# Weight tiles of the first 512 tokens requested three places ahead of their rounding instead of two

**Trace summary.** How to read it: one execution, slowest core, us unless ns; L and a number is a source line. 1 busy time by engine, 2 the same in 40 slices (tenths; PEclk the granted TensorE clock), 3 DMA queues, 4 the chain that set the end, 5 groups by cost and what they waited for, 6 DMA issues and landing times.

```text
span 1512.2 us, 20750 instructions
## 1 busy us (share of the span) xinstructions
PE 1479.5 (98%) x7002; PEld 1229.6 (81%) x7002; DVE 810.3 (54%) x1340; ACT 542.8 (36%) x996; POOL 655.8 (43%) x525
## 2 busy tenths in 40 slices
PE   7799999999999999999999999999999999999999
PEld 7677778888788888888888888888888888888898
DVE  5656476855867647655464444534633533543444
ACT  5545354534434324432342222444322322322322
POOL 5667565657523335321251152878813313312211
PEclk9899999999999999999999999999999999999999
DMA  9997586876767665745656564395775485475595
GB/s 251 297 352 253 191 271 225 278 244 223 266 209 232 205 232 169 236 145 156 228 178 199 179 195 156 119 360 219 267 260 174 138 282 185 148 232 180 173 326 189
DMA packets 180375, 333.51 MB, mean 221 GB/s; under 512 B 13872, under 2 KB 68144, under 8 KB 172592
## 3 DMA queue, kind: packets, MB, share of 16 engines
q1 hardware_dynamic: 175088, 322.75, 64.8%
q10 hardware_dynamic: 5184, 9.44, 1.9%
HBM read 256.90 MB, written 75.24 MB: 220 GB/s over the span
## 4 chain that ended last, share of the span: by engine, by line
PE 88%; DVE 4%; ACT 3%; issue 3%; DMA 1%; POOL 1%; SPq 1%; ACTq 0%; DVEq 0%
PE round L1673 13%; PE round L1675 13%; PE round L1676 13%; PE y_bank L1701 9%; PE y_bank L1702 8%; PE y_bank L1703 8%; PE third_bank L1673 5%; PE third_bank L1675 5%; PE third_bank L1676 5%; PE att_bank L1606 2%; PE round L1559 1%; PE round L1561 1%; PE round L1560 1%; ACT xops L1215 1%; PE att_bank L1611 1%
## 5 line engine op out<-in xcount | busy, mean ns | idle before, releaser
L663 POOL TENSOR_TENSOR h<-hid,h 128x512 fp32r<-128x512 f32 (+1 forms) x156 | 201.1, 1290 | 515.4 <-ACT h L1172 515.2
L1673 PE MATMUL round<-xops,wring 128*128 128x512 f32 (+1 forms) x930 | 356.6, 383 | 3.3 <-DVE c L1397 2.8
L1676 PE MATMUL round<-xops,wring 128*128 128x512 f32 (+1 forms) x930 | 352.7, 379 | 0.0
L1675 PE MATMUL round<-xops,wring 128*128 128x512 f32 (+1 forms) x930 | 352.7, 379 | 0.0
L1462 DVE TENSOR_TENSOR y_sb<-y_sb,y_bank 128x512 f32<-128x512 f32 x232 | 158.5, 685 | 229.8 <-PE y_bank L1703 229.4
L1673 PEld LDWEIGHTS round<-xops,wring 128*128 128x128 f32 x930 | 174.8, 188 | 39.0 <-DVE c L1397 3.2
L1676 PEld LDWEIGHTS round<-xops,wring 128*128 128x128 f32 x930 | 174.8, 188 | 33.4
L1675 PEld LDWEIGHTS round<-xops,wring 128*128 128x128 f32 x930 | 175.0, 188 | 31.5
L1172 ACT ACTIVATE h<-hid 128x512 fp32r<-128x512 f32 (+1 forms) x156 | 95.4, 612 | 203.9 <-DVE hid L1423 125.6
L1701 PE MATMUL y_bank<-h,wout 128*128 128x512 f32 x384 | 151.7, 395 | 0.0
L1703 PE MATMUL y_bank<-h,wout 128*128 128x512 f32 x384 | 149.7, 390 | 0.0
(11 more groups left out here) (202 smaller groups left out, 2570.9 us busy)
## 6 DMA issues: line engine op xcount, KB each, us to landing
wring<-kept SPq DMA_DIRECT2D x216, 512.0 KB, 4.1
wout<-kept_o SPq DMA_DIRECT2D x36, 1024.0 KB, 6.8
wring<-kept SPq DMA_DIRECT2D x108, 256.0 KB, 3.3
stage<-x_dram SPq DMA_DIRECT2D x32, 512.0 KB, 5.9
kept<-wring SPq DMA_DIRECT2D x9, 1792.0 KB, 9.5
kept<-wring SPq DMA_DIRECT2D x12, 1024.0 KB, 6.2
raw<-w_g SPq DMA_DIRECT2D x21, 512.0 KB, 5.6
x_dram<-y_sb SPq DMA_DIRECT2D x36, 256.0 KB, 4.2
```

Of the source, the lines that this page charges most:

```text
L663: pool.tensor_tensor(h[:, t, 1, 0:cols], hid[:, t, 0:cols], h[:, t, 0, 0:cols].bitcast(F32), ALU.subtract).then_inc(h_lo_ready, 1)
L1673: pe.matmul(dst[:, 0:g.cols], hi, x1, start=(i in (1, 5) and c == 0), stop=False, skip_group_check=True)
L1675: pe.matmul(dst[:, 0:g.cols], hi, x2, start=False, stop=False, skip_group_check=True)
L1676: mm = pe.matmul(dst[:, 0:g.cols], lo, x1, start=False, stop=(c == 1), skip_group_check=True)
```

**Timings so far.**

| | before |
|---|---|
| time, median of 3 runs | 1513.75 us (1512.98 to 1514.53) |
| profiled execution's own time | not listed apart from these three runs |
| its span | 1512.2 us |
| TensorE matmul busy | 1479.5 us, 98% |
| VectorE busy | 810.3 us, 54% |
| GpSimd busy | 655.8 us, 43% |
| ScalarE busy | 542.8 us, 36% |

**Computes.**

```python
def attn(q, k, v):                                   # [8, 8, 576, 64]
    q_s = softmax(q, axis=-1)
    k_s = softmax(k, axis=2)                         # over the positions
    kv = einsum('bhsd,bhse->bhde', k_s, v)
    return einsum('bhsd,bhde->bhse', q_s, kv)

def moe(x, w_gate, w_val, w_out):                    # 512 -> 1536 -> 512
    g = x @ w_gate
    return (g * sigmoid(g) * (x @ w_val)) @ w_out

def moe2(x, w1, w2, w3, w_out):                      # 512 -> 768 -> 512
    return maximum(maximum(x @ w1, x @ w2), x @ w3) @ w_out
```

**Patch.** A tile is requested three places ahead of the tile about to be rounded, so that four tiles (the one to be rounded and three more) occupy the four staging places; at the start three tiles are requested instead of two. The wait ahead of a request is as before: the tile that had the place must have been subtracted. With the new distance this is the tile just before the one about to be rounded, where it was the one before that.

```diff
@@ -1037,8 +1037,8 @@
                 act.dma_start(unit_stage[n % STAGES], src).then_inc(unit_in[n % STAGES], 16)
 
             def split_unit(n):
-                if n + 2 < UNITS1:
-                    load_unit(n + 2)
+                if n + 3 < UNITS1:
+                    load_unit(n + 3)
                 j, part = divmod(n, 3)
                 if part < 2 and j >= 3:
                     act.wait_ge(gate_done if part == 0 else val_done, j - 2)
@@ -1279,6 +1279,7 @@
                 if (step, n) == ("KM", 2):
                     load_unit(0)
                     load_unit(1)
+                    load_unit(2)
```

**Outcome.** The kernel now needs 0.52% more time.

| | before | after |
|---|---|---|
| time, median | 1513.72 us (1512.98 to 1514.53, 4 runs) | 1521.58 us (1521.12 to 1524.20, 4 runs) |
| ratio, 95% interval | | 1.0052 (1.0039 to 1.0064) |
| profiled execution: its time, its span | span 1512.2 us | 1521.12 us, span 1519.3 us |
| TensorE matmul busy | 1479.5 us | 1481.5 us |
| ScalarE busy | 542.8 us | 542.0 us |

The kernel became slower by 7.9 us. No engine got more instructions, as the first part of the page shows for the kernel before and for the changed one (busy time, share, instructions), and no busy time differs by more than 2.0 us (TensorE's); so most of the time went into waits.

What follows compares the result with a forecast made beforehand. After about 160 us TensorE hardly idles, so a delay in the stretch before is carried to the end. About 2.5 us come through; with small losses and gains, 1513.75 + 2.3 = about 1516.0 us, range 1512.3 to 1519.5.

Steps and rivals of the forecast that it cites:

- the transfer waits were no waits of TensorE: Until about 160 us: ScalarE waited 3.8 us for output-weight tiles, some 3 us for others; none of it TensorE's own.
- the new wait bites at the output tiles: At the two tiles after a value product, requests wait for GpSimd's subtraction; the rounding at 121.36 moves by 2.8 us.
- The one delay that the prediction let through: Around 125 us, the chain of waits runs from ScalarE's key-value scaling through weight rounding to GpSimd's; about 2.5 us come through.
- in the start-up the new wait and the old transfer wait about cancel: In the start-up, the added wait for GpSimd and the removed wait for transfers about offset each other.
- into ScalarE's idle time: In the later loops, most of the estimated 12 us of new stalls falls where ScalarE is idle anyway.
- 1 to 3 us each, some 12 us in all: New stalls in ScalarE's queue in seven of the later loops, against 4 us saved there.

**Why the prediction had the side right and the size wrong.**

The main cause is shown: the wait that the change puts in ScalarE's queue. With three places of lead and four staging places, a request goes into the place of the tile rounded just before, so ScalarE may issue it only when GpSimd has subtracted from that tile, and all of ScalarE's later work stands behind it. The wait alone, with no request made earlier, took the kernel from 1514.41 to 1519.97 us on one chip (ratio 1.0038), against 1.0052 for the change; with a fifth staging place, which takes away the wait and keeps the early requests, it took 1512.78 us (ratio 0.9992, no loss).

The prediction said slower, 1516.0 us with a range of 1512.3 to 1519.5, and gave the largest chance, 0.5, to a time within 0.2% of the old one; the median was 1521.58, 0.52% slower. In what follows, a gate is the start of ScalarE's tanh of one of the twelve gate products, and the lag is how much later than before it comes. The chain that ended last is the profile's: the work followed back from the last instruction, at each step to what released it.

- That the transfer waits were no waits of TensorE, so that little could be gained, is borne out in part. With ScalarE's transfer waits cut from 7.4 to 1.6 us and no new waits, the kernel with five places took 1.6 us less by the medians, and its interval still holds no gain. But in its profiled execution the second gate came 2.1 us earlier than before (47.12 against 49.23) and the twelfth 3.8 us, and the chain that ended last in the kernel before runs, in the start-up, through a transfer for which an output tile's rounding waited:

```profile
38.60 5.25 DMA hid<-w_o
43.85 0.02 issue
43.88 0.63 ACT wout L1050
```

  The Trainium skill ("Trainium Kernel Development and Optimization", Best Practices) advises to double-buffer so that transfers overlap compute. The changed kernel's trace agrees as far as the transfers go, 7.4 to 0.3 us; what the deeper lead cost stood in another wait.
- That the new wait bites at the output tiles, behind GpSimd's subtraction, was right: with the request moved away from there the kernel took 1514.35 us (ratio 1.0008).
- The one delay that the prediction let through, "about 2.5 us" around 125 us, was right too. The lag grew there by 2.4 us, from 1.8 at the seventh gate to 4.2 at the eighth, and the chain that ended last in the changed kernel runs there through a subtraction and the request behind it:

```profile
124.86 1.24 POOL xops L596
126.10 0.02 issue
126.12 0.38 ACTq L1037
```

- The step that failed is what the prediction put at nothing beside this one delay: that "in the start-up the new wait and the old transfer wait about cancel", and that all the other stalls fall "into ScalarE's idle time". The start-up cost 1.8 us and a second stall, around 141 us, 1.4 us; 1.8 + 2.4 + 1.4 = 5.6 us is the lag at the twelfth gate.
- The start-up did not cancel. There the waits for GpSimd at five roundings are 5.9 us (0.47 + 1.01 + 1.30 + 1.29 + 1.79), against 2.8 us of transfer waits before (0.53 + 1.03 + 1.21) at three of them. With the change made at the start alone the kernel took 1517.41 us, 3.0 us more, and its twelfth gate was 2.0 us late. The chain that ended last, 41.5 to 47 us of the changed kernel (start, duration, what), shows how:

```profile
41.57 0.64 ACT xops L1050
42.22 0.07 issue
42.28 1.29 POOL xops L596
43.57 0.02 issue
43.59 0.33 ACTq L1037
43.93 0.05 issue
43.98 0.64 ACT xops L1050
44.62 0.07 issue
44.68 1.31 POOL xops L596
45.99 0.02 issue
46.01 0.33 ACTq L1037
46.34 0.05 issue
46.39 0.63 ACT wout L1050
```

  Subtraction 1.29, request 0.33 and rounding 0.64 us now form one closed chain of 2.41 us a tile (41.57 to 43.98 to 46.39). Two engines that worked side by side take turns.
- The second stall is at the next output tile, and there too subtraction and request lie on the chain that ended last:

```profile
140.37 2.02 POOL xops L596
142.40 0.02 issue
142.42 0.33 ACTq L1037
```

  The value tile was rounded at 139.68, and the output tile's rounding follows at 142.87. With the change made at the start alone, neither this step nor the one around 125 us is there: the lag is about 2.0 us from the seventh gate to the twelfth.
- The stalls were also put too small, at "1 to 3 us each, some 12 us in all": from 58 us on the output tiles have eight, with 20.1 us, the longest 4.3 us. Four of them are 1.85 to 1.87 us long, which is the closed chain alone: subtraction and request behind the rounding of the value tile. Most of this did fall into idle time: of the 20.1 us, 2.4 + 1.4 = 3.8 us reached the gates.
- The rest of the 7.1 us between the two spans, 1.5 us, came where the change does nothing, in a stretch at the lower clock that the profiled execution before didn't have (below). That it belongs to every run of the changed kernel is not shown: only one execution of it was profiled.

**What to carry to other kernels.**

The lead of a request and the number of buffers belong together: a request made k places ahead into k + 1 places needs the buffer of the tile just handled, and where its last reader is another engine, the issuing queue stops until that reader is done. One more buffer, or one place less of lead, gives the reader a whole step of slack. When a change adds a wait to an in-order queue, don't size it by the old end times of the engine waited for, but by the closed chain of reader, request and producer that it makes, and then see whether it sits at the point of the loop where two items follow back to back. Ask of each such wait by itself whether the chain that feeds the bottleneck runs through it: here it did in three places, the start-up and two later output tiles, and the prediction counted one.

**What the runs showed of the hardware.**

TensorE's clock fell in different places of nearly equal work. Windows of 5 us (busy time of PE, PEld, DVE, ACT and POOL, then the granted clock, DMA share and GB/s), the kernel before and then the changed one:

```profile
195.00:200.00 5.00, 3.58 (x18) 2.92 (x19) 3.17 (x6) 2.11 (x4) 0.67 (x1) 1.00 0.70 242
200.00:205.00 5.00, 5.00 (x27) 4.08 (x26) 3.84 (x11) 3.74 (x8) 3.79 (x4) 1.00 0.32 95
```

```profile
200.00:205.00 5.00, 3.02 (x10) 2.39 (x11) 3.04 (x6) 2.01 (x4) 1.04 (x1) 0.83 0.81 315
205.00:210.00 5.00, 5.00 (x25) 4.01 (x24) 4.12 (x10) 2.47 (x6) 2.15 (x3) 0.82 0.13 40
```

In both kernels TensorE had been idle for 2.8 us just before (to 196.41 and to 201.98). The kernel before went on at full clock, 2.4 GHz. In the changed one matmuls came every 0.43 us from 204.23 to 206.36 instead of every 0.23 us, that is at about half, the 1.2 GHz level. The lag, 5.6 us before it, was 7.1 us behind it (208.30 against 201.16 at the same product) and stayed so to the end. The kernel with the added wait alone, at the old distance of requests, had such a stretch at the same point (granted 0.71 from 200 to 205 us). The other three kernels had the same idle time of 2.8 us and no such stretch. So a nearly equal idle time came with a loss of 1.5 us in two traces of six and with none in four. The Trainium skill ("TensorE: Matmul & The Clock Gate", Part 1) says that the monitor behind the clock runs freely and doesn't start with the kernel, so that the point of a change differs from run to run; these traces fit that, but no run here shows it to be the cause, and the two kernels with the fall are also the two with the added wait from start to end.
